# Moving three normalizations and two sets of weight sums inside an attention + two-layer MoE kernel

### Which function is being tuned?

```python
# q, k, v: (8, 8, 576, 64); p: (8, 8, 32, 64)
def _attn_ref(q, k, v, p):
    p_packed = sm_attn(p, k, v)              # first attention: 32 packed rows per head
    return sm_attn(q, p_packed, p_packed)    # second attention: 576 queries over 32 keys

def _moe_ref(x, w_in, w_out, alpha):         # 4608 x 512, d_ff 2048
    h = x @ w_in
    g = np.maximum(h, 0.0) + alpha * np.minimum(h, 0.0)
    return g @ w_out

def _moe2_ref(x, w_gate, w_val, w_out):      # d_ff 1536
    g = x @ w_gate
    return (g / (1.0 + np.exp(-g)) * (x @ w_val)) @ w_out

def reference(...):
    attn = _attn_ref(q, k, v, p)
    x = attn.transpose(0, 2, 1, 3).reshape(4608, 512)
    return _moe2_ref(_moe_ref(x, ...), ...)
```

### Which lines change?

The normalization of the second attention of batch 2, half 1, is put at slot 52 in the place of 56 (`norm` 9 to 5; its row sums stay at `at + 3`). For the odd batches' first halves in the later periods it is put at `at + 5` in the place of `at + 3`, and their row sums at `at + 3` in the place of `at + 2`. In the last period the odd batch's second attention of half 1 begins at slot 211 in the place of 208. Of the 18 sets of weights, number 1 is made at slot 87 in the place of 98, and number 6 at slot 170 in the place of 162; both keep their sums in the buffer of y's copies, as number 5 (slot 151) does before, and the waits follow.

```diff
-_second_attention(2, 1, 47, 9, MID)
+_second_attention(2, 1, 47, 5, MID)
...
-    _second_attention(2 * _p + 1, 0, _s + 10)
-    _second_attention(2 * _p + 1, 1, _s + 16)
+    _second_attention(2 * _p + 1, 0, _s + 10, 5)
+    _second_attention(2 * _p + 1, 1, _s + (16 if _p + 1 < B // 2 else 19))
...
-KEEP_AT = [75, 98, 115, 120, 138, 151, 162, 179, 184, 204, 211, 216, 221, 226, 231, 236, 241, 246]
+KEEP_AT = [75, 87, 115, 120, 138, 151, 170, 179, 184, 204, 211, 216, 221, 226, 231, 236, 241, 246]
...
-STAGED = KEEP_AT.index(151)
+STAGED = [KEEP_AT.index(s) for s in (87, 151, 170)]
...
         def weight_sums(j):
-            return (f(2880, 1024) if j == STAGED else f(4224, 1024) if j < EARLY_KEEPS else late_sums[:, :])
+            return (f(2880, 1024) if j in STAGED else f(4224, 1024) if j < EARLY_KEEPS else late_sums[:, :])
...
-                sums = before(e, "sums") // 2
-                if sums:
-                    once.wait_ge(*low_of(("s", sums - 2 if sums - 1 == STAGED else sums - 1, 1)))
+                beside = [j for j in range(before(e, "sums") // 2) if j not in STAGED]
+                if beside:
+                    once.wait_ge(*low_of(("s", beside[-1], 1)))
...
             def y_copy(c):
                 once.wait_ge(y_stored, 16 * c)
-                if before(("sums", STAGED, 0), "ycopy") == c:
-                    once.wait_ge(*low_of(("s", STAGED, 1)))
+                for j in STAGED:
+                    if before(("sums", j, 0), "ycopy") == c:
+                        once.wait_ge(*low_of(("s", j, 1)))
...
                 if half == 0:
-                    if j == STAGED:
+                    if j in STAGED:
                         once.wait_ge(y_stored, 16 * before(e, "ycopy"))
```

### What does the profiler show before the change?

How to read it: one execution, slowest core, us unless ns; L and a number is a source line. 1 busy time by engine, 2 the same in 40 slices (tenths; PEclk the granted TensorE clock), 3 DMA queues, 4 the chain that set the end, 5 groups by cost and what they waited for, 6 DMA issues and landing times.

```text
span 1567.8 us, 24849 instructions
## 1 busy us (share of the span) xinstructions
PE 1554.8 (99%) x9330; PEld 1436.1 (92%) x9330; DVE 1111.7 (71%) x1954; ACT 710.5 (45%) x1426; POOL 176.2 (11%) x193
## 2 busy tenths in 40 slices
PE   9999999999999999999999999999999999999999
PEld 6999999999999999999988888888888889999999
DVE  4555669877898878887855686557765685677666
ACT  4665567555775557655622253223421251233223
POOL 2654331000100001014200000000000000000000
PEclk9999999999999999999999999999999999999999
DMA  7343223332543434347576766776666667877867
GB/s 271 115 130 123 77 90 100 120 120 100 175 142 122 149 115 162 112 169 280 195 240 204 241 199 196 236 236 214 182 235 221 223 201 254 305 262 250 291 203 222
DMA packets 132519, 293.16 MB, mean 187 GB/s; under 512 B 13472, under 2 KB 41136, under 8 KB 132400
## 3 DMA queue, kind: packets, MB, share of 16 engines
q1 hardware_dynamic: 120560, 249.08, 49.5%
q0 software_dynamic: 11840, 42.48, 7.1%
HBM read 239.61 MB, written 51.90 MB: 186 GB/s over the span
## 4 chain that ended last, share of the span: by engine, by line
PE 90%; DVE 7%; ACT 1%; issue 1%; DMA 0%; DVEq 0%; ACTq 0%
PE acc L1030 12%; PE h L817 9%; PE side L817 9%; PE h L819 9%; PE h L818 9%; PE side L818 9%; PE side L819 9%; PE acc L1034 6%; PE acc L817 5%; PE acc L819 5%; PE acc L818 5%; DVE piece L1485 2%; DVE mixed L1485 1%; DVE floats L1704 1%; DVE g L1485 1%
## 5 line engine op out<-in xcount | busy, mean ns | idle before, releaser
L1030 PE MATMUL acc<-g,w 128*128 128x288 f32 x1792 | 272.3, 294 | 0.0
L1030 PEld LDWEIGHTS acc<-g,w 128*128 128x128 f32 x1792 | 249.0, 188 | 0.0
L1369 ACT ACTIVATE rows_b<-side 128x512 f32<-128x512 f32 (+1 forms) x60 | 33.4, 556 | 285.6 <-PE side L819 285.6
L1168 ACT ACTIVATE g<-floats 128x288 fp32r<-128x288 f32 x192 | 85.3, 444 | 170.2 <-DVE floats L1704 121.6
L817 PE MATMUL h<-attn,mixed 128*128 128x288 f32 x512 | 157.5, 308 | 2.6 <-DVE g L1485 1.2
L1034 PE MATMUL acc<-g,w 128*128 128x288 f32 x896 | 156.1, 296 | 0.0
L819 PE MATMUL h<-attn,mixed 128*128 128x288 f32 x512 | 151.1, 295 | 0.0
L818 PE MATMUL h<-attn,mixed 128*128 128x288 f32 x512 | 151.0, 295 | 0.0
L1034 PEld LDWEIGHTS acc<-g,w 128*128 128x128 f32 x896 | 131.2, 188 | 0.0
L1168 ACT ACTIVATE piece<-floats 128x512 fp32r<-128x512 f32 (+3 forms) x217 | 128.7, 617 | 3.7 <-PE side L819 2.9
L1485 DVE TENSOR_TENSOR g<-floats,g 128x288 fp32r<-128x288 f32 x192 | 87.4, 455 | 51.1 <-ACT g L1168 49.8
(11 more groups left out here) (291 smaller groups left out, 3932.7 us busy)
## 6 DMA issues: line engine op xcount, KB each, us to landing
ring<-w_scratch SPq DMA_DIRECT2D x90, 512.0 KB, 4.3
wring<-d_scratch SPq DMA_DIRECT2D x168, 256.0 KB, 2.9
ring_c<-w_scratch SPq DMA_DIRECT2D x60, 512.0 KB, 4.0
w_scratch<-piece POOLq DMA_DIRECT2D x36, 512.0 KB, 3.8
floats<-w_in SPq DMA_DIRECT2D x64, 256.0 KB, 3.2
ring_b<-w_scratch SPq DMA_DIRECT2D x30, 512.0 KB, 5.0
d_scratch<-piece POOLq DMA_DIRECT2D x42, 256.0 KB, 3.8
ring<-d_scratch SPq DMA_DIRECT2D x42, 256.0 KB, 3.0
```

The lines of the kernel that those rows point to most:

```text
L1030: pe.matmul(acc[:, m, 0:CH], w2[:, j, x, m * P:(m + 1) * P], g[:, s % 2, 0, :], start=False, stop=False)
L1168: return nc.scalar.activation(dst, src, ACT.Copy, **kw)
```

### How long did it take before?

| | before |
|---|---|
| median of three runs | 1568.69 us (1568.65 to 1568.77) |
| the profiled execution's own time | 1569.57 us |
| its span | 1567.8 us |
| TensorE (PE) busy | 1554.8 us, 99% |
| VectorE (DVE) busy | 1111.7 us, 71% |
| ScalarE (ACT) busy | 710.5 us, 45% |
| GpSimd (POOL) busy | 176.2 us, 11% |
| DMA, mean | 187 GB/s |
| chain of waits that ended last | PE 90%, DVE 7%, ACT 1%, issue 1% |

### Did it help?

The kernel needs nearly the same time, 0.31% less.

| | before | with the change |
|---|---|---|
| median of 8 runs each | 1568.99 us (1568.65 to 1570.87) | 1564.83 us (1564.06 to 1565.8) |
| ratio, 95% interval | | 0.9969 (0.9961 to 0.9978) |
| span of the profiled execution | 1567.8 us | 1563.5 us |
| TensorE (PE) busy | 1554.8 us | 1552.0 us |
| VectorE (DVE) busy | 1111.7 us | 1111.0 us |

What follows compares the result with a forecast made beforehand. TensorE was taken to bound the kernel where the change acts; at most about 3.2 us of its gaps won, 1 us given back, a gain of about 2 us, gave 1566.6 us, range 1565.1 to 1568.8 us.

Steps and rivals of the forecast that it cites:

- the bound: Where the change acts: TensorE bounds the kernel, busy 1554.8 of 1567.8 us, with no matrix multiplication added or removed.
- the mechanism: Where the change acts: it can win only gaps in which TensorE waits for VectorE or ScalarE, or open new ones.
- six places: Gaps at 226.8, 288.8, 668.6, 357.0 us and slot 162, together 2.2 us, plus about 0.1 us of the window from 460.
- the set moved to slot 87 would open no gap: Slot 87 stands in its first attention as slot 151 does, and 500 to 520 us shows no gap.
- what is given back: Two or three new gaps of 0.3 us at slots 82, 170 to 175 and 211 to 216: 1 us lost.
- at most about 3.2 us can be won: TensorE's gaps beside the moved work: 2.2 us, about 0.1 us of a window, and 0.9 us for late stalled matmuls.
- its idle time plus 0.15 us: At each stall: the matmul starts later than idle time says, estimated 0.15 us each, together 0.9 us more.
- The largest gap: At 226.8 us: 0.66 us behind a VectorE normalization that took 1.68 us and is now four slots earlier.
- The rival that did not come: At the packed attention: ScalarE waits for a store, four stalls of 1.5 us, 1572.5 us; slower by over 0.2%: chance 0.05.

### Why was the prediction wrong?

**The main cause of the gain.** TensorE computes the same products; it no longer stands still at eight places in the slots, where VectorE was late with something that TensorE needs: 0.93 + 0.49 + 0.33 + 0.76 + 0.83 + 0.76 + 0.38 + 0.45 = 4.93 us, at 226.8, 288.8, 478.8, 668.6, 357.0, 547.0, 684.0 and 686.9 us of the kernel before. (A stall is measured as the distance between the starts of two matmuls above the usual one, 0.133 us for 288 columns, summed over 1.5 us; that sum is also called excess.) Two new places cost 0.32 + 0.36 = 0.68 us. The slots gained 4.20 us by the trace, the kernel 4.2 us by the medians (3.5 to 6.1 us by the interval of the ratio).

**Right: the bound and the mechanism.** The prediction said that TensorE bounds the slots and that only its waits can be won, named six places, and said that the set moved to slot 87 would open no gap. All hold: the six places are gone, and with set 1 alone at slot 87 the windows from 300 to 360 us have PE busy 20.00 of 20 us. That the gain is local is shown too: with only the normalizations moved the slots' excess fell by 2.90 us, with set 1 alone by 0.72, with set 6 alone by 0.33, 3.95 in sum against 4.20 together.

**Nearly right: what is given back.** 1 us was forecast, in two or three gaps of 0.3 us at slots 82, 170 to 175 and 211 to 216. It was 0.68 us in two, at slot 173 and at about slot 210. None came at slot 82.

**Wrong: "at most about 3.2 us can be won".** This term of the sum, the stalls that would go, was 4.93 us. The step that failed is its count and its price: one pair of stalls was put at nothing, and each of the others was priced too low. The missing 1.7 us have two parts. With 0.3 us less given back than forecast, they are the whole error in the slots: a gain of 3.2 - 1 = 2.2 us was forecast, and 4.93 - 0.68 = 4.25 us came. (The time missed by 1.8 us alone, since the forecast started from 1568.69 us, and the median of eight runs of the kernel before is 1568.99 us.)

- 0.83 us were not counted. The last batch's second attention moves from slot 208 to 211, and two stalls of 0.38 and 0.45 us (684.0, 686.9) go with it: with this move alone both are gone and nothing is new. The prediction named that stretch only for what would land there. The trace of before had both stalls, but only the second shows any idle time on PE (0.19 us). The weight loads show both (PEld, before):

```profile
684.05 0.19 PEld L817 LDWEIGHTS h<-attn,mixed 128*128 128x128 f32 x1 [0.34 <-DVE floats L1704]
686.89 0.19 PEld L817 LDWEIGHTS h<-attn,mixed 128*128 128x128 f32 x1 [0.42 <-DVE floats L1704]
```

- 0.9 us are price: the six stalls that were counted came to 4.10 us. A stall was priced at its idle time plus 0.15 us. That is right for the stalled matmul alone: at 288.8 us, 0.27 us idle is 0.43 us late. But the matmul behind it comes 0.21 to 0.24 us later in the place of 0.13 (227.07 after 226.83 here), about another 0.1 us at every stall:

```profile
226.83 0.40 PE L817 MATMUL h<-attn,mixed 128*128 128x288 f32 x1 [0.66 <-DVE g L1485]
227.07 0.30 PE L818 MATMUL h<-attn,mixed 128*128 128x288 f32 x1
227.20 0.29 PE L819 MATMUL h<-attn,mixed 128*128 128x288 f32 x1
```

And where one piece was late, so was the next: 357.0 and 547.0 have a second stall 0.6 us on that shows no idle time on PE. Idle 0.39 and 0.34 us cost 0.83 and 0.76 us. And the stall at 478.8, priced at 0.1 us of a window and 0.15 us, was 0.33 us.

**What one row hid.** The largest gap, 0.93 us at slot 56, was put down to a normalization that took 1.68 us, with no word on why it took so long. It was a collision: its multiplication takes 0.75 us, and took 1.68 us beside a GpSimd subtraction of 1.29 us. With that one subtraction given to VectorE the multiplication took 0.76 us and the gap was gone, with the normalization left in its place. With the change, at slot 52, it finds GpSimd idle (DVE):

```profile
208.27 0.75 DVE L1664 TENSOR_TENSOR floats<-floats 128x576 f32<-128x576 f32 x1
```

So the forecast had the right place, but in part by luck: it did not ask what GpSimd does at slot 52. GpSimd stands idle there from 205.7 to 211.1 us, between two subtractions. All nine VectorE operations of that size and kind that began beside such a subtraction in the kernel before ended 0.61 to 0.62 us behind its end, so beside one the multiplication would have been slow again (argued from these, not run).

**The rival that did not come.** Waits of ScalarE on stores of the kept pieces, which hold the ring of four `piece` buffers, with four stalls of 1.5 us, were the way to slower. No such thing happened with the change. Stalls of that size are near: with set 4 four slots later they were 0.49, 0.75, 0.94 and 1.30 us, and in a kernel with three sets moved on, set 6 from slot 170 to 171 among them, 0.52, 1.02 and 0.39 us stood near set 6. But by the traces TensorE waits at six of these seven places for other operations of VectorE, and at one (0.94 us) for the low part of a piece; that the ring or a store is behind any of them is not shown.

**Open.** The new gap of 0.36 us at 670.8 us comes only when the last two normalization moves are made together; why was not found. Outside the slots the two traces differ by 0.70 us less excess in the first 52 us with the change and 0.58 us more behind the slots. Over fourteen traces, all of kernels with the same start, the first scatters from 18.4 to 21.0 us and the second from 2.1 to 3.4 us, so no cause is claimed for either.

### What carries over to other kernels?

When TensorE is 99% busy, measure its stalls as the distance between matmul starts against the usual distance, at every place, and not as idle time: here the idle times between 100 and 780 us were 3.3 us, while stalls worth 4.93 us went. Then look at both ends of each move, for what it removes as well as for where it lands, and at the other engine that works there at the time. Small moves of side work are not smooth: one slot later gained 0.78 us for one set (138 to 139), and near another (170 to 171, in a kernel that moved two more) a gap of 0.32 us gave way to 1.93 us, so each is worth a run of its own. And when kernels of different length are compared stretch by stretch, let the stretches end at the same work and not at the same time: here a fixed end at 792 us made an old stall of 0.44 us look new.

### What did the runs show of the hardware?

A VectorE multiplication of 128x576 with both operands in SBUF took 1.68 us in the place of 0.75 when a GpSimd subtraction had begun 0.23 us before it; the median of the kernel's 15 such multiplications is 0.751 us. Nine VectorE operations of that size with both inputs in SBUF began beside such a subtraction, and all ended 0.61 to 0.62 us behind its end. A stalled TensorE paid about 0.1 us beyond the wait, since the matmul behind the stalled one started 0.21 to 0.24 us after it and not 0.13. The slots of one kernel repeated to 0.02 us in excess (6.40 and 6.42 us in two executions), while the first 52 us scattered by 2.6 us and the part behind the slots by 1.3 us over fourteen traces of kernels that start alike.
